# Gate preparation moved between the diagonal blocks of the attention set-up

**Profile.** One profiled execution on the slowest core, in us unless ns is written; L12 is line 12 of the kernel. 1 busy time (PEld: TensorE's weight loads), 2 busy tenths in 40 slices (PEclk: granted clock), 3 DMA queues, 4 the chain that ended last, 5 costly groups with the idle time before them and its releaser, 6 DMA issues.

```text
span 1198.2 us, 29078 instructions
## 1 busy us (share of the span) xinstructions
PE 1134.0 (95%) x11584; PEld 1078.3 (90%) x11584; DVE 647.7 (54%) x1552; ACT 461.3 (38%) x1048; POOL 358.1 (30%) x378
## 2 busy tenths in 40 slices
PE   5498899889999999999999999999999999999996
PEld 3396687677899999999999999999999999999996
DVE  4975877755346465565646557533525253534342
ACT  1125655567433334333333334422424242433331
POOL 4275899145100220202112010333222222223233
PEclk9999999989999999999999999999999999999998
DMA  6343554772799410101111010462424242424221
GB/s 133 78 125 76 136 120 104 218 226 49 274 377 360 141 41 20 40 20 40 33 47 40 0 62 29 181 222 77 168 71 169 63 169 63 170 75 171 67 75 52
DMA packets 81962, 137.29 MB, mean 115 GB/s; under 512 B 10922, under 2 KB 69906, under 8 KB 80570
## 3 DMA queue, kind: packets, MB, share of 16 engines
q1 hardware_dynamic: 67850, 87.97, 25.0%
q0 software_dynamic: 12992, 28.75, 7.4%
q10 hardware_dynamic: 1008, 18.97, 4.2%
HBM read 81.96 MB, written 53.77 MB: 113 GB/s over the span
## 4 chain that ended last, share of the span: by engine, by line
PE 72%; DVE 1%; issue 0%; ACT 0%; POOL 0%; ACTq 0%; POOLq 0%
PE ps_x L1361 18%; PE ps_x L1451 17%; PE ps_h L1350 17%; PE ps_h L1429 17%; PE ps_r L1409 2%; PE ps_r L1400 1%; DVE hg L1769 0%; ACT hg L1559 0%; POOL out_dram L1316 0%; DVE w_parts L1732 0%; PE ps_r L1468 0%; DVE x_raw L1762 0%; PE ps_r L1378 0%; ACT yT_d L1577 0%; PE ps_r L1376 0%
## 5 line engine op out<-in xcount | busy, mean ns | idle before, releaser
L1451 PE MATMUL ps_x<-hg,w_parts 128*128 128x400 f32 x1152 | 230.2, 346 | 0.0
L1361 PE MATMUL ps_x<-w_parts,hg 128*128 128x400 f32 x1152 | 229.6, 345 | 0.0
L1350 PE MATMUL ps_h<-xg,w_parts 128*128 128x384 f32 x1152 | 222.2, 338 | 0.0
L1429 PE MATMUL ps_h<-xg,w_parts 128*128 128x400 f32 x1116 | 220.6, 345 | 1.1 <-DVE w_parts L1732 1.1
L1361 PEld LDWEIGHTS ps_x<-w_parts,hg 128*128 128x128 f32 x1152 | 209.6, 188 | 0.0
L1350 PEld LDWEIGHTS ps_h<-xg,w_parts 128*128 128x128 f32 x1152 | 204.0, 188 | 2.5 <-DVE elu_parts L1626 2.5
L1429 PEld LDWEIGHTS ps_h<-xg,w_parts 128*128 128x128 f32 x1116 | 202.7, 188 | 4.0 <-issue 3.1
L1451 PEld LDWEIGHTS ps_x<-hg,w_parts 128*128 128x128 f32 x1152 | 206.0, 188 | 0.0
L1769 DVE SCALAR_TENSOR_TENSOR hg<-ps_h,hg 128x400 fp32r<-128x400 f32 x128 | 73.6, 575 | 242.5 <-ACT hg L1559 239.6
L1296 POOL DMA_INDIRECT xs_scratch<-x,rows_now x48 | 49.4, 1030 | 393.3 <-DVE rows_now L1706 294.4
L1559 ACT ACTIVATE hg<-ps_h 128x400 fp32r<-128x400 f32 x128 | 64.7, 505 | 253.8 <-PE ps_h L1429 251.4
(11 more groups left out here) (175 smaller groups left out, 1326.3 us busy)
## 6 DMA issues: line engine op xcount, KB each, us to landing
xs_scratch<-pads SPq DMA_DIRECT2D x2, 5502.0 KB, 42.4
x_rows<-xs_scratch SPq DMA_DIRECT2D x17, 614.1 KB
kqT<-in_kqT_dram SPq DMA_DIRECT2D x48, 192.0 KB, 3.7
carried<-in_w_dram ACTq DMA_DIRECT2D x3, 3072.0 KB
w_raw<-in_w_dram ACTq DMA_DIRECT2D x3, 3072.0 KB
xs_scratch<-pads SPq DMA_DIRECT2D x6, 1375.5 KB, 16.5
inversion<-in_w_io_dram SPq DMA_DIRECT2D x4, 1536.0 KB, 13.1
out_dram<-pads SPq DMA_DIRECT2D x1, 4800.0 KB, 30.0
```

Source lines behind the costliest of these rows:

```text
L1350: mm = nc.tensor.matmul(ps_h[f % 2][:, 0:TB], wi[:, a, k, f * P:(f + 1) * P], xr[:, b, k, :], start=(i == 0), stop=(i == len(passes) - 1))
L1361: mm = nc.tensor.matmul(ps_x[t][:, 0:DG], act_r[:, f % RING, a, t * P:(t + 1) * P], wo[:, b, f, :], start=(f == 0 and i == 0), stop=(f == ...
L1429: mm = nc.tensor.matmul(ps_h[f % 2][:, 0:TR], w1, xg[:, b, k, :], start=(m == 0), stop=(m == len(passes) - 1))
L1451: mm = nc.tensor.matmul(ps_y[k][:, 0:TR], w2r[i][:, a, s, k * P:(k + 1) * P], hg[:, s % RING, b, :], start=(s == 0 and m == 0), stop=(s == ...
```

**Starting point.**

| | us |
|---|---|
| median of 3 runs | 1198.22 |
| lowest, highest | 1196.54, 1199.99 |
| profiled execution: its own time, its span | 1200.0, 1198.2 |
| PE busy in the span | 1134.0 (95%) |
| VectorE, ScalarE, GpSimd busy | 647.7, 461.3, 358.1 |
| mean granted TensorE clock | 0.991 of full speed |

**Task.**

```python
def _attn_ref(q, k, v, beta):
    k_n = k / (np.linalg.norm(k, axis=-1, keepdims=True) + 1e-06)
    state = np.zeros((B, H, D, D), dtype=np.float32)
    for t in range(S):
        kt, vt, bt = (k_n[:, :, t], v[:, :, t], beta[:, :, t, None])
        y[:, :, t] = np.einsum('bhd,bhde->bhe', q[:, :, t], state)
        v_old = np.einsum('bhde,bhd->bhe', state, kt)
        state = state + bt[:, :, :, None] * np.einsum('bhd,bhe->bhde', kt, vt - v_old)

def _moe_ref(x, w_in, w_out):                       # 3072 x 384, d_ff 2048
    h = x @ w_in
    g = np.where(h > 0.0, h, np.exp(np.minimum(h, 0.0)) - 1.0)
    return g @ w_out

def _moe2_ref(x, w_gate, w_noise, noise, w1, w2):   # 8 experts, F 1024
    noisy_logits = x @ w_gate + np.log1p(np.exp(x @ w_noise)) * noise
    top2 = np.argpartition(-noisy_logits, 2, axis=1)[:, :2]
    ...
            h = np.maximum(x[mask] @ w1[e], 0.0)
            out[mask] += top2_w[mask, k, None] * (h @ w2[e])
```

**Patch.** Between diagonal blocks, from block 5 on, TensorE turns two chunks of the output weights and multiplies the two before them; chunks 14 and 15 and the last products stay behind the last block. The weights come in through the four buffers of `k_in` instead of two of their own, and the products go to two PSUM banks beside the turned chunks. Key loads 3 and 4 wait for earlier blocks, loads of output weights are issued between key loads, and the loads of `k_in` for the loop wait for the last turned chunk. `root_of(0)` comes ahead of `take_blocks(4)`, `scale(0)` ahead of `turn_norms(0)`, and `KEEP_BUSY` goes from 18 to 12.

```diff
--- before.py
+++ after.py
@@ -58,7 +58,7 @@
 
 
 PREPARED = 12
-KEEP_BUSY = 18
+KEEP_BUSY = 12
 
 
 
@@ -110,7 +110,7 @@
         lane_x = cut(2, GSETS, BLK * BLK // 4)
         lane_t = [None, cut(GSETS, BLK, BLK), cut(GSETS, BLK, BLK)]
         ident, later = cut(P), cut(P)
-        wo_in, wo_turned = cut(2, D), cut(2, DK, P)
+        wo_turned = cut(2, DK, P)
         wgn = cut(DK, GATES)
 
 
@@ -122,7 +122,8 @@
         ps_k, ps_p, ps_g = ([psum[:, i + j] for j in range(2)] for i in (0, 2, 6))
         ps_y, ps_s = psum[:, 4], psum[:, 5]
         ps_d = psum[:, 0:2]
-        ps_gate = psum[:, 6]
+        ps_wo = psum[:, 6:8, 0:D]
+        ps_gate = psum[:, 6:8, D:D + FT1 // 2 * GATES]
         lane_t[0] = psum[:, 2:6].rearrange("p (s b) (i c) -> p s (b i) c", s=GSETS, c=BLK)
 
 
@@ -135,6 +136,7 @@
 
         kqT = [sb(f"kqT{i}", [P, NG, 2, QP, P]) for i in range(DEEP)]
         k_in = [sb(f"k_in{i}", [P, H, DH]) for i in range(K_DEEP)]
+        wo_in = [k.rearrange("p u d -> p (u d)") for k in k_in]
         v_in = [sb(f"v_in{i}", [P, H, DH]) for i in range(2)]
         rhs = [sb(f"rhs{i}", [P, H, DH]) for i in range(KEPT)]
         x = [sb(f"x_of{i}", [P, H, DH]) for i in range(KEPT)]
@@ -183,7 +185,7 @@
         state_updated = sems("state_updated")
         warmed = sem("warmed")
         wgn_loaded = sem("wgn_loaded")
-        wo_loaded = sems("wo_loaded")
+        wo_loaded = sems("wo_loaded", K_DEEP)
         wo_turned_ps = sem("wo_turned_ps")
         wo_turned_sb = sem("wo_turned_sb")
         gate_done = sem("gate_done")
@@ -209,6 +211,11 @@
 
         def rows_of(r):
             return slice(r * BLK, (r + 1) * BLK)
+
+        def chunks_with(i):
+
+            at = 2 * (i - KT_BUFS - 1)
+            return (at, at + 1) if at >= 0 else ()
 
         def inverse_of(n, r):
 
@@ -296,7 +303,16 @@
             sp.dma_start(turned[:, :, half(0)], given[:, :, half(0)]).then_inc(beta_moved, 16)
             for r in range(0, NR, 2):
                 sp.dma_start(turned[r:r + 2, :, half(1)], given[2 - r:4 - r, :, half(1)]).then_inc(beta_moved, 16)
-            for i in range(2, KT_BUFS + 1):
+            def load_output_weights(f):
+                if f >= K_DEEP:
+
+                    sp.wait_ge(wo_turned_ps, f - K_DEEP + 1)
+                sp.dma_start(wo_in[f % K_DEEP], w_io[:, WI_COLS + f * D:WI_COLS + (f + 1) * D]
+                             ).then_inc(wo_loaded[f % K_DEEP], 16)
+
+            load_kT(2)
+            for i in range(3, KT_BUFS + 1):
+                sp.wait_ge(chunk_done, i - 2)
                 load_kT(i)
             sp.wait_ge(beta_moved, 48)
             sp.dma_start(beta_sb[:].rearrange("p s i -> p (s i)"), beta_turned).then_inc(beta_loaded, 16)
@@ -307,15 +323,16 @@
 
                 sp.wait_ge(chunk_done, i - KT_BUFS + 1)
                 load_kT(i)
-            sp.dma_start(wgn, w_gn).then_inc(wgn_loaded, 16)
-            for f in range(FT1):
-                if f >= 2:
-
-                    sp.wait_ge(wo_turned_ps, f - 1)
-                sp.dma_start(wo_in[:, f % 2], w_io[:, WI_COLS + f * D:WI_COLS + (f + 1) * D]).then_inc(wo_loaded[f % 2], 16)
+                if i == KT_BUFS + 1:
+                    sp.dma_start(wgn, w_gn).then_inc(wgn_loaded, 16)
+                for f in chunks_with(i):
+                    load_output_weights(f)
+            for f in chunks_with(NIT // 2):
+                load_output_weights(f)
             sp.wait_ge(kqT_cleared, DEEP)
             for n in range(2, DEEP):
                 load_kqT(n)
+            sp.wait_ge(wo_turned_ps, FT1)
             for n in range(K_DEEP):
                 load_k(n)
             for n in (2, 3):
@@ -446,19 +463,30 @@
                                  start=True, stop=True)
 
             def turn_output_weights(f):
-                pe.wait_ge(wo_loaded[f % 2], f // 2 * 16 + 16)
+                pe.wait_ge(wo_loaded[f % K_DEEP], f // K_DEEP * 16 + 16)
                 if f >= 2:
                     pe.wait_ge(wo_turned_sb, f - 1)
                 for k in range(DK):
-                    mm = nc.tensor.transpose(psum[:, f % 2, k * P:(k + 1) * P], wo_in[:, f % 2, k * P:(k + 1) * P], ident)
+                    mm = nc.tensor.transpose(ps_wo[:, f % 2, k * P:(k + 1) * P], wo_in[f % K_DEEP][:, k * P:(k + 1) * P], ident)
                 mm.then_inc(wo_turned_ps, 1)
 
             def gate_columns(f):
                 pe.wait_ge(wo_turned_sb, f + 1)
+                at = f // 2 * GATES
                 for k in range(DK):
-                    mm = nc.tensor.matmul(ps_gate[:, f * GATES:(f + 1) * GATES], wo_turned[:, f % 2, k], wgn[:, k],
+                    mm = nc.tensor.matmul(ps_gate[:, f % 2, at:at + GATES], wo_turned[:, f % 2, k], wgn[:, k],
                                           start=(k == 0), stop=(k == DK - 1))
                 mm.then_inc(gate_done, 1)
+
+            def gate_work(i):
+                for f in chunks_with(i):
+                    if f == 0:
+                        pe.wait_ge(ident_cleared, 3)
+                        pe.wait_ge(wgn_loaded, 16)
+                        pe.wait_ge(masked, 8)
+                    turn_output_weights(f)
+                    if f >= 2:
+                        gate_columns(f - 2)
 
             def products_of_keys(n, g):
 
@@ -560,18 +588,12 @@
                 if i < 4:
                     products_of_keys(i // 2, i % 2)
                 diagonal_blocks(i)
+                gate_work(i)
+            gate_work(NIT // 2)
 
             pe.wait_ge(blocks_taken, NIT // 2)
-
-            pe.wait_ge(ident_cleared, 3)
-            pe.wait_ge(wgn_loaded, 16)
-            pe.wait_ge(masked, 8)
-            for f in range(FT1 + 1):
-                if f < FT1:
-                    turn_output_weights(f)
-                if f:
-                    gate_columns(f - 1)
-
+            gate_columns(FT1 - 2)
+            gate_columns(FT1 - 1)
             pe.wait_ge(gate_taken, 1)
             for j in range(KEEP_BUSY, BLK):
                 pe.wait_ge(row_done[0], j)
@@ -702,12 +724,13 @@
                 if f >= 2:
 
                     act.wait_ge(gate_done, f - 1)
-                nc.scalar.activation(wo_turned[:, f % 2].rearrange("p k t -> p (k t)"), psum[:, f % 2, 0:D], ACT.Copy
+                nc.scalar.activation(wo_turned[:, f % 2].rearrange("p k t -> p (k t)"), ps_wo[:, f % 2], ACT.Copy
                                      ).then_inc(wo_turned_sb, 1)
 
             def take_gate():
                 act.wait_ge(gate_done, FT1)
-                nc.scalar.activation(gate, ps_gate[:, 0:FT1 * GATES], ACT.Copy).then_inc(gate_taken, 1)
+                nc.scalar.activation(gate.rearrange("p (c b e) -> p b c e", b=2, e=GATES),
+                                     ps_gate.rearrange("p b (c e) -> p b c e", e=GATES), ACT.Copy).then_inc(gate_taken, 1)
 
             def set_gate():
 
@@ -729,13 +752,14 @@
                     nc.scalar.activation(masks[to * PADH:(to + 1) * PADH, g, 1, :], later[i * PADH:(i + 1) * PADH, :], ACT.Copy
                                          ).then_inc(masks_cleared, 1)
             for i in range(NIT // 2):
-                take_blocks(i)
                 if i == 4:
                     root_of(0)
+                take_blocks(i)
                 if i == 8:
                     root_of(1)
-
-            for f in range(FT1):
+                for f in chunks_with(i):
+                    take_turned(f)
+            for f in chunks_with(NIT // 2):
                 take_turned(f)
             take_gate()
             act.wait_ge(cleared, len(by_pool))
@@ -910,8 +934,8 @@
             to_set_lanes(0, (0, 1))
             square_norms(0)
             take_norms(0)
+            scale(0)
             turn_norms(0)
-            scale(0)
             eliminate(dve, nc.vector, 0, 0, range(0, PREPARED))
             to_set_lanes(1, (2, 3))
             square_norms(1)
```

**Predicted.** TensorE was taken to bound nearly all of the kernel, so a solve start near 90.5 instead of 98.83 us gains 8 us, root and key loads perhaps one more. Forecast 1189.2 us, range 1185.0 to 1195.0.

**Effect.** New time over old: 0.9884, so faster.

| | before | after |
|---|---|---|
| median, us | 1199.11 | 1183.79 |
| lowest to highest, us (4 runs each) | 1196.54 to 1200.49 | 1183.49 to 1184.41 |
| ratio, 95% interval | | 0.9884 (0.9866 to 0.9903) |
| profiled execution: its time, its span | 1200.0, 1198.2 | 1184.0, 1182.2 |
| TensorE busy | 1134.0 | 1133.9 |

The account below looks back on a forecast made before the run.

Parts of the forecast that it names:

- TensorE's chain through blocks, gate and clock matmuls: Set-up: TensorE's chain is what is late, and some 16 us lie open to a shorter one.
- VectorE's end stays ahead of the gate: Set-up: VectorE has the first inverses out at about 82 us before the change; its end was to stay before the gate's.
- the gate at 79 us: End of gate preparation: gate due between 75 and 87 us, taken as 79, against 90.41 before.
- pauses inside blocks stay in part: Diagonal blocks: gaps while ScalarE copies a block get filled, pauses inside blocks partly stay; hence 79 us for the gate.
- the gate's own 31.0 us: Gate preparation behind the blocks: 59.39 to 90.41 us in the kernel before, added whole to the six blocks.
- the lower end of 75 us: Earliest gate time forecast, with six blocks after block 5 at 1.8 us each, only their matmuls counted.
- its 1.8 us for a block: Diagonal blocks: 1.8 us each if only matmuls count, from the first row's 5.8 for three; 3.75 with gaps.
- six more clock-keeping matmuls by columns: Between gate and solve loop: 14 to 20 in their loop, 3200 to 4352 columns, so 8.05 us become 10.9.
- the early root and the spaced key loads: Set-up: root a copy earlier (0.6 us) and key loads no longer crowding block 1 may bring one more microsecond.
- the crowded block 1: Set-up: key loads crowd block 1; ending that, together with the earlier root, may bring one microsecond.
- the loop's start for the end's: Whole kernel: the solve loop's start, near 90.5 instead of 98.83 us, passes to the end, a gain of 8 us.
- The way to a slower kernel: Block 7 late, second set's roots and GpSimd's columns slip 15 us, loop stalls: about 1205 us; chance of slower 0.03.

**Why the prediction had the direction and the mechanism and fell short on the size.**

The main cause: gate work between the diagonal blocks runs in time in which TensorE stood still. With the gate preparation put back behind the blocks and all else kept, the gate is copied at 87.0 us instead of 74.9, the solve loop starts at 97.9 instead of 85.3, idle time in front of the block matmuls is 21.5 us instead of 10.1, and the kernel takes 1193.7 us instead of 1183.8. That is 9.9 us of the whole 15.3 by the medians, and 14.6 us of 16.0 in the profiled executions (spans 1196.8, 1182.2 and 1198.2).

- The prediction said that TensorE's chain through blocks, gate and clock matmuls sets the loop's start, and VectorE's does not. That held: VectorE writes the first inverses out from 75.2 to 78.9 us, and the loop starts at 85.3. It also said that VectorE's end stays ahead of the gate; that failed, as the gate is copied at 74.9 us. With all but two of the clock matmuls taken away the loop starts at 80.4 and TensorE waits 2.45 us for VectorE, so the two chains are now within 5 us.
- It put the gate at 79 us, from 33.5 for block 5, 31.0 for the gate work, and 14.5 for six blocks. Measured is 74.9: block 5 ends at 32.7; the six blocks, each from its first matmul to the first transpose behind it, take 2.2, 4.0 and four times 1.5 us, 12.1 in all; the other 30.1 us are gate work. This is the step that failed in size: "pauses inside blocks stay in part" was given too much, for pauses stayed in two blocks of six only (0.3 and 2.3 us), and the gate's own 31.0 us was carried over with waits in it that the change removes. Even the lower end of 75 us was too late: its 1.8 us for a block came from a window that holds 438 matmuls, 3.4 blocks and not three, and an uncut block takes 1.5 us.
- It said that six more clock-keeping matmuls by columns make 8.05 us into 10.9. They took 10.0 us. Taking six away moves the loop's start by 3.0 us, wherever the gate work stands, so the loop's start lost 3.0 us by them. Whether the end of the kernel lost as much is open: with six fewer the median fell by 3.0 us with the gate work between the blocks and rose by 0.6 with it behind them, and the profiled executions became 0.2 and 3.0 us shorter.
- It gave one microsecond to the early root and the spaced key loads. With the old order of loads, root and scaling put back, in the interleaved kernel, block 5 is copied 2.5 us later and the loop starts 2.8 us later; a pause of 4.1 us returns inside block 1, made up for in part by shorter pauses behind it. The prediction named the crowded block 1 and priced its pause at a part of a microsecond.
- It took the loop's start for the end's. The loop starts 13.6 us earlier and the kernel is 15.3 us faster by the medians, 16.0 in the profiled executions. The part beyond 13.6 lies in the stretch where the loop shares the chip with the loads of the ELU weights. From the 14th output copy to the 18th the kernel before takes 43.6 us (220.67 to 264.26), the kernel after 40.7 (207.57 to 248.23), and the other five executions 40.9 to 42.9. The granted clock over it reads 0.88 and 0.92, and TensorE waits 1.8 and 0.6 us for keys and queries. Among those five, which start the loop at five other times, the stretch varies by 2.0 us by itself, so the 2.4 us beyond the loop's start are not shown to be the change's, and with 13.6 us alone the time would have been 1185.5 us, inside the predicted range: that it came out below is in part luck.
- The way to a slower kernel, in which late blocks delay GpSimd's columns, did not come: the norms of the second group were rooted at 49.8 us against 52.7. Block 7 was copied later than before (44.0 us against 41.9), but the copy ended at 44.6 us, and VectorE, busy until then, came to turn it at 47.1.

What stands behind the pauses named "issue", the traces narrow down and no run isolates. In the kernel before they cut eight of the twelve blocks behind their 23rd to 27th matmul; a block is 128 matmuls and 128 weight loads, so the pauses recur every 256 instructions or so. The profile of each kernel has a queue of its own for instructions (transfers, MB, share):

```profile
q8 instruction: 83, 1.36, 0.5%
```

These are transfers of 16,384 bytes. In the traces of all seven kernels, each of the 54 pauses of 0.2 us and more that are put down to "issue" between 9 and 60 us ends 1.25 to 1.82 us after such a transfer has ended, and the transfer itself takes 0.9 to 1.5 us. In block 1 of the kernel before it ran from 14.47 to 16.01 us and TensorE went on at 17.44; in the kernel after it ran from 11.32 to 12.26 us, and block 1 was not cut. An uncut block runs its 256 instructions in 1.5 us, less than such a transfer and the time behind it take together. The Trainium skill, page "Runtime: NRT & Kernel Launch", section "Instruction fetch mechanics", says that instructions stream in by blocks of 16 KiB, 256 instructions, by the sequencer's own transfers, the next while the current one runs, and that the crossing is mostly hidden. The size of the transfers and the spacing of the pauses agree with the 256; that the crossing is hidden does not hold for the blocks that follow one another, at 0.25 to 4.1 us for each pause. It holds for the last four blocks of the kernel after, which have 3.7 us of gate work between them, 18 matmuls in the profile where a block has 128 in 1.5 us. No run changed the instruction supply alone.

**What to carry to other kernels.**

A stage that is busy for half of its time, in many small matmuls, and a stage that is busy all the time with few long ones want to be mixed: the sum is read from the busy times of both, with the gaps of the first all but dropped. When a term is carried over from a row, take out the waits that the change removes. After a chain has become shorter, look again at what stood at its end to fill time: here six matmuls more, meant to keep the clock, moved the loop's start by 3 us.

**What the runs showed of the hardware.**

- Clock-keeping matmuls of equal size (two records each in the profile) gave 4 to 5 records in each microsecond at the start of their stretch and 8 to 9 at its end, with a granted clock of 1.00, the 2.4 GHz level, in all rows. TensorE had been busy for 16.8 of the 17 us before. In the kernel before the counts go from 4 and 5 to 8 in the same way. Records of the clock matmuls alone in the kernel after, one window each:

```profile
77.00:78.00 1.00, 1.00 (x4) 1.00 (x4) 1.00 0.35 97
78.00:79.00 1.00, 1.00 (x5) 1.00 (x5) 1.00 0.42 127
...
81.00:82.00 1.00, 1.00 (x8) 1.00 (x7) 1.00 0.41 82
...
83.00:84.00 1.00, 1.00 (x9) 1.00 (x8) 1.00 0.22 52
```

- With only two of them left the first 32 solve matmuls took 1.50 us instead of 0.88. The Trainium skill, page "TensorE: Matmul & The Clock Gate", section "Part 1: The HAM clock gate (the "warmup" mystery)", tells of an array clock that is either 1.2 or 2.4 GHz. Durations that nearly halve agree with that; the granted clock of 1.00 in the same rows does not show it, so a column of the profile that reads full speed is no proof of matmuls at full speed.
- Pauses of up to 4.1 us in the middle of a series of matmuls without any wait between them, for which the profile names no engine, each ending 1.25 to 1.82 us after a transfer of 16,384 bytes on the instruction queue. In the kernel before the one in block 1 began while the transfers moved 182 to 185 GB/s (13 to 15 us), and the instruction transfer that it waited out began 3.2 us later than in the kernel after (14.47 against 11.32 us) and took 1.54 us against 0.94. From 15 us on the other transfers were all but still (34 and 5 GB/s). The pause went when two key loads were held back until earlier blocks were done.
